# Retention followed by two feed-forward layers: four chunks ahead of the feed-forward part in place of five

### What does this kernel compute?

```python
# retention: batch 2, 8 heads, 768 tokens, head size 64
gamma = 1.0 - 2.0 ** (-5.0 - np.arange(H))
for t in range(S):
    state = gamma * state + outer(k[t], v[t])
    y[t] = scale * q[t] @ state
x = y as [1536 tokens, 512]
# two feed-forward layers, 512 -> 2048 -> 512
h = x @ w_in;  x = softplus(h) @ w_out
h = x @ w_in2; out = (h * clip(h + 3, 0, 6) / 6) @ w_out2
```

### What does the change do?

Chunk 4's state update and read-out move from ahead of the first token tile into slot 0 of it; its scores stay ahead, but are written to the PSUM banks of the interleaved chunks and wait for the remainder of x of chunk 2. The splits of weight slots 0 to 2 move from the turns of chunks 2 to 4 to those of chunks 1 to 3, and the loads of these slots are issued one chunk earlier. Inside the tile the loads keep their order and their waits (FIRST + 2 is 6, as EARLY + 1 was).

```diff
--- before.py
+++ after.py
@@ -42,7 +42,7 @@
 
 WARM_UP = 8
 FIRST = TB // C
-EARLY = FIRST + 1
+EARLY = FIRST
 CHUNKS = B * NC
 LOW = 12
 HIGH = NF - LOW
@@ -259,7 +259,7 @@
                 load_weights(n, n % 2)
 
             def load_qk(g):
-                if g >= EARLY + 1:
+                if g >= FIRST + 2:
                     sp.wait_ge(scores_done, 2 * (g - 2 + 1))
                     if (g - 2) % NC:
                         sp.wait_ge(q_dec_ready, states(g - 2))
@@ -285,19 +285,19 @@
             load_kv(1)
             load_qk(2)
             load_kv(2)
+            next_weights(0)
             load_qk(3)
-            next_weights(0)
             load_kv(3)
+            next_weights(1)
             load_qk(4)
             load_kv(4)
-            next_weights(1)
+            next_weights(2)
             load_qk(5)
             load_kv(5)
-            next_weights(2)
             for f in range(NF - AHEAD):
-                if EARLY + 1 + f < CHUNKS:
-                    load_qk(EARLY + 1 + f)
-                    load_kv(EARLY + 1 + f)
+                if FIRST + 2 + f < CHUNKS:
+                    load_qk(FIRST + 2 + f)
+                    load_kv(FIRST + 2 + f)
                 next_weights(f + AHEAD)
             with sp.Fori(NF // 2, LAYERS * NF // 2) as turn:
                 n = turn * 2
@@ -381,8 +381,8 @@
             act.preload_act_table_set("natural_log_exp_and_others")
             for g in range(EARLY):
                 round_x(g)
-                if g >= 2:
-                    split_hi(g - 2, g % 2, g - 2)
+                if g >= 1:
+                    split_hi(g - 1, (g - 1) % 2, g - 1)
             act.wait_ge(hidden_free, 2)
             step(0, 0, 0)
             step(1, 1, 0)
@@ -483,10 +483,10 @@
                     mask_scores(g + 1)
                 renew_state(g)
                 rest_of_x(g)
-                if g >= 2:
-                    split_lo(g - 2, g % 2, g - 2)
+                if g >= 1:
+                    split_lo(g - 1, (g - 1) % 2, g - 1)
+            mask_scores(EARLY)
             step(0, 0, 0)
-            mask_scores(EARLY)
             step(1, 1, 0)
             for f in range(NF - 2):
                 g = EARLY + f
@@ -508,7 +508,9 @@
                 pe.wait_ge(*landed(g, 0))
                 if g >= 2:
                     pe.wait_ge(probs_ready, 2 * (g - 1))
-                if g >= EARLY:
+                if g == EARLY:
+                    pe.wait_ge(x_ready, g - 1)
+                if g > EARLY:
                     pe.wait_ge(x_ready, g)
                     pe.wait_ge(state_ready, updates(g - 1))
                 for a in range(PAIRS):
@@ -603,20 +605,19 @@
             pe.wait_ge(zeroed, 2)
 
             score(0)
-            for g in range(FIRST):
+            for g in range(EARLY):
                 score(g + 1)
                 renew(g)
                 read_out(g)
-            renew(FIRST)
-            read_out(FIRST)
 
             first_tile = slice(0, TB)
             pe.wait_ge(x_ready, FIRST)
+            pe.wait_ge(state_ready, updates(FIRST - 1))
             to_hidden(0, 0, first_tile, 0)
             to_hidden(0, 0, first_tile, 1)
             for f in range(NF):
                 g = EARLY + f
-                if g < CHUNKS:
+                if f > 0 and g < CHUNKS:
                     score(g)
                 if f + 2 < NF:
                     to_hidden(0, 0, first_tile, f + 2)
```

### Where does the old version spend its time?

The page is one execution under the profiler, slowest core; times in us unless marked ns, Lnnn a source line. Parts: engine busy times, 40 slices in busy tenths (PEclk is TensorE's granted clock), DMA queues, the critical chain, the costliest instruction groups (busy, mean ns, idle before and its releaser), DMA issues.

```text
span 585.4 us, 7535 instructions
## 1 busy us (share of the span) xinstructions
PE 576.6 (98%) x2864; PEld 477.7 (82%) x2864; DVE 252.7 (43%) x392; ACT 179.4 (31%) x261; POOL 34.0 (6%) x32
## 2 busy tenths in 40 slices
PE   7899999999999999999999999999999999999997
PEld 6788888888788888788888888888888888888886
DVE  3767565552532332655564733232433332433332
ACT  1263434452534332655554401110310110310112
POOL 2624330000000000000000000000000000000000
PEclk8999999999999999999999999999999999999999
DMA  8746352231000000033223000000100000100001
GB/s 312 274 136 213 123 184 73 75 105 37 0 1 0 1 0 0 1 107 107 76 103 109 0 1 0 1 0 1 72 0 0 0 0 0 72 0 0 0 0 72
DMA packets 11971, 33.05 MB, mean 56 GB/s; under 512 B 1456, under 2 KB 1456, under 8 KB 11952
## 3 DMA queue, kind: packets, MB, share of 16 engines
q1 hardware_dynamic: 11952, 32.78, 16.1%
HBM read 29.63 MB, written 3.15 MB: 56 GB/s over the span
## 4 chain that ended last, share of the span: by engine, by line
PE 96%; ACT 1%; DMA 1%; DVE 1%; issue 0%; SPq 0%; DVEq 0%
PE psum L567 30%; PE psum L568 29%; PE psum L569 29%; PE psum L555 2%; PE psum L517 2%; PE psum L533 2%; PE psum L547 1%; DMA qk_lead<-qk_in 1%; ACT lin L362 0%; DVE lin L444 0%; ACT lin L360 0%; DVE probs_lead L414 0%; SPq L268 0%; ACT lin L358 0%; ACT w_low L344 0%
## 5 line engine op out<-in xcount | busy, mean ns | idle before, releaser
L567 PE MATMUL psum<-x_hi,w_low 128*128 (+1 forms) x288 | 113.2, 393 | 0.2
L567 PE MATMUL psum<-g_hi,w_low 128*128 128x512 f32 x288 | 112.9, 392 | 0.0
L569 PE MATMUL psum<-x_hi,w_low 128*128 (+1 forms) x288 | 112.1, 389 | 0.0
L568 PE MATMUL psum<-x_lo,w_low 128*128 (+1 forms) x288 | 112.1, 389 | 0.0
L569 PE MATMUL psum<-g_hi,w_low 128*128 128x512 f32 x288 | 112.1, 389 | 0.0
L568 PE MATMUL psum<-g_lo,w_low 128*128 128x512 f32 x288 | 112.1, 389 | 0.0
L364 ACT ACTIVATE lin<-psum,three 128x512 f32<-128x512 f32 x48 | 33.1, 691 | 217.2 <-PE psum L569 208.3
L447 DVE SCALAR_TENSOR_TENSOR lin<-lin,psum 128x512 f32<-128x512 f32 x48 | 33.0, 687 | 115.8 <-ACT lin L364 115.8
L444 DVE SCALAR_TENSOR_TENSOR lin<-psum,lin 128x512 f32<-128x512 f32 x48 | 33.1, 689 | 110.5 <-ACT lin L362 110.5
L567 PEld LDWEIGHTS psum<-x_hi,w_low 128*128 128x128 f32 x288 | 54.1, 188 | 13.1 <-DVE lin L444 1.1
L358 ACT ACTIVATE lin<-psum 128x512 f32<-128x512 f32 x48 | 28.8, 600 | 116.6 <-PE psum L569 116.5
(11 more groups left out here) (56 smaller groups left out, 572.0 us busy)
## 6 DMA issues: line engine op xcount, KB each, us to landing
stage<-weights_in SPq DMA_DIRECT2D x32, 512.0 KB, 3.4
qk<-qk_in SPq DMA_DIRECT2D x16, 256.0 KB, 3.2
kv<-kv_in SPq DMA_DIRECT2D x6, 512.0 KB, 3.3
out_t<-stage SPq DMA_DIRECT2D x12, 256.0 KB, 2.2
qk_lead<-qk_in SPq DMA_DIRECT2D x8, 256.0 KB, 6.2
kv_lead<-kv_in SPq DMA_DIRECT2D x4, 512.0 KB, 7.0
table<-table_in SPq DMA_DIRECT2D x1, 512.0 KB, 5.1
kv<-kv_in SPq DMA_DIRECT2D x2, 256.0 KB, 8.1
```

The lines of the kernel that those rows point to most:

```text
L567: pe.matmul(to, w[0], x[0], start=start, stop=False)
L568: pe.matmul(to, w[0], x[1], start=False, stop=False)
L569: return pe.matmul(to, w[1], x[0], start=False, stop=stop)
```

### How fast was the old version?

| | |
|---|---|
| median of 3 runs | 588.46 us (587.31 to 588.63) |
| the profiled execution: its time, its span | 587.17 us, 585.4 us |
| PE busy, share of the span | 576.6 us, 98% |
| DVE busy, ACT busy, POOL busy | 252.7 us, 179.4 us, 34.0 us |
| chain that ended last | PE 96%, ACT 1%, DMA 1%, DVE 1% |
| PE waits in the first 120 us | 2.3 us for the q, k load of a chunk, 1.7 us for a renewed state, 1.5 us for the first memset |
| first feed-forward matmul starts | at 31.02 us |
| scores of chunk 4, read-out of chunk 4 | 22.20 us, up to 31.08 us |
| on DVE: masking of a chunk, renewal of a state, remainder of a weight slot | 1.28 us, 0.85 us, 1.22 to 2.03 us |

### What happened to the run time?

Change in run time: +9.2%.

The changed kernel takes 642.5 us (median of 4 runs, 640.18 to 643.9) against 588.39 us before: 1.092 times as long, 95% interval 1.0906 to 1.0941. The forecast was 638 us, in a range of 624 to 651.

A forecast was written before the change was run, and what follows sets the result against it. The prediction took TensorE to bound the kernel, so every wait put in front of it is paid in full. It summed 588.5 + 39 + 9 + 2.5 to about 639 us and predicted 638 us, range 624 to 651.

The forecast's parts named there:

- The size of the wait: In six slots of the first tile, TensorE stands still about 6.4 us each after the read-out: 39 us.
- The order on the two engines: In the slot, VectorE reaches chunk 4+f's remainder of x, awaited by the next scores, only behind weight slot f+3's split.
- The clock: Behind each of the six longer waits, the granted clock drops, costing 1 to 2 us each, together 9 us.
- Ahead of the tile: Chunk 4's score waits for chunk 2's remainder; tile starts slightly earlier, 3 us of chunk 4 come later: net +2.5 us.
- The other side of the forecast: Slots' loads run ahead, hiding the weight transfer; only the tile's earlier start is left, about 587 us; faster had chance 0.03.

### Why was the prediction right?

The forecast was 638 us with a chance of 0.95 for slower; 642.5 us was measured, and each term of its sum can be set beside a number.

The main cause of the 54 us is the place of one load. In the loop of loads, weight slot f+3 stands behind the kv load of chunk 6+f, which waits for the read-out of chunk 4+f. The change moved that read-out from the slot before into the same slot and left the load order as it was. With the weight load put ahead of the two chunk loads, and nothing else altered in the changed kernel, it took 591.42 us, 1.0068 times the kernel before. The other way round, with the kv load in the kernel before made to wait for one read-out more, that kernel took 639.61 us. The first shows that the late weight load is needed for the loss, the second that late loads are enough, without moving the chunk.

The size of the wait. The forecast summed transfer, split, three activations, rounding and remainder to 9.4 us from the end of the read-out, against 2.95 us of TensorE's own work, and took six slots: 39 us. Measured were 9.0 us in slot 0 and six waits of together 37.2 us. The small excess lies at the front: the split began 4.60 us after the end of the read-out (48.31 - 43.71), not 4.99 us. What followed was sized right: from the start of the split to the scores 4.42 us, against 4.4 us in the sum.

The order on the two engines. The forecast said that VectorE reaches the remainder of x only behind its split, while its sum went along ScalarE: split, activations, rounding. The sum had the right path and the sentence the wrong engine. In all six slots VectorE had finished its split and stood idle for 0.39 to 1.16 us until ScalarE had rounded x:

```profile
51.78 0.69 DVE L438 TENSOR_TENSOR x_lo<-psum,x_hi 128x512 fp32r<-128x512 f32 x1 [0.39 <-ACT x_hi L350]
```

With ScalarE's and VectorE's order turned round (x first, split after) and the loads left late, the scores had no such wait and the hidden product waited for its weights in their place, 2.8 to 3.3 us in each of the six slots; that kernel took 629.91 us. So the order on the two engines decides which matmul pays and how much, and the load decides that something is paid.

The clock. The forecast added 9 us for slower matmuls behind the six waits. The trace has TensorE busy 14.3 us longer for the same 2864 instructions, with a granted clock of 0.50, the lower level, from 52 to 56 us and again behind each wait. Ahead of the tile an update and read-out took 4.63 us in place of 2.80 (1.63 + 1.71 + 1.29 against 0.89 + 0.89 + 1.02); net, TensorE is busy 1.2 us longer there (23.9 us, against 25.6 us before less the 2.9 us of chunk 4 that moved), and the rest, some 13 us, is 2.2 us in a slot. When TensorE was given matmuls of zeros to do in the waits, 5.1 us in each of six slots, the clock stayed at 1.00 in five of the six, the kernel took 630.19 us and was 12 us faster for doing 30.4 us of additional work. With the fill twice as long the clock was 1.00 from 30 us on, and TensorE's busy time without the fill was 576.5 us, that of before. The mechanism was right and this term was sized about one third too low (9 against 13 us): its measure was the 3 us at 0.50 behind the 2.3 us wait at the start, while behind a wait of 6 us the lower clock met over 4 us of work (52.73 to 56.97 us in slot 0).

The Trainium skill says the same in TensorE: Matmul & The Clock Gate, HAM oscillation: a loop in which every turn ends in a wait for a load has its clock throttled again in every turn, so that the cost is paid per turn and not once. This trace agrees, with the drops behind the six waits of 5.9 to 6.5 us.

Ahead of the tile. The forecast gave +2.5 us, as a tile that starts slightly earlier and 3 us of chunk 4 that come later. The tile started later, not earlier: its first matmul at 31.89 us against 31.02. Set against the 1.7 us wait that is gone, the new waits are 2.4, 1.4 and 0.3 us, net 2.4 us; the clock drop of 1.2 us net stood in no term, and the first wait was 0.5 us longer (2.8 against 2.3 us), which is scatter: in the kernel before with its later loads made late, whose start is the same, it was 3.5 us. The kernel with the weight loads first is about 4 us slower than the one before (1.3 us of that is a longer first wait in its profile, 3.6 against 2.3 us). The wait of 2.4 us comes from the PSUM bank that chunk 4's scores share with chunk 2's read-out (with other banks it was gone, for 0.6 us elsewhere); the earlier split on VectorE made it about 0.9 us longer (with the split back in its old place it was 1.5 us).

The total is closer than its terms. Against the profiles the waits in the slots were 2 us too high, the clock behind them 4 us too low and everything else 1.6 us too low (4.1 against 2.5 us); that the first of these hid a third of the other two is luck.

The other side of the forecast, that the weight loads would run ahead and leave 587 us, did not occur, but it names what the change needed. With the weights first and the score of chunk 4 moved behind the read-out of chunk 3, the four-chunk arrangement took 587.16 us, 0.9988 of the kernel before with an interval of 0.9975 to 1.0001: at best a tie. The tile starts 3.9 us earlier there (27.15 against 31.02 us), and 3 us of that are given back as chunk work inside it, since TensorE is the bound in both places. The one gain found, 0.9963 (0.9952 to 0.9974), is not of this change: the qk load of chunk 1 issued ahead of the mask table in the kernel before, 585.97 us; where in the kernel it arises the profile does not show.

### What carries over to other kernels?

When work moves to a later stage, every wait in the load queue that names it moves too, and so does whatever stands behind that wait in program order; look at the loads that come after a wait, not only at the one that has it. In a kernel in which one engine is busy 98% of the time, moving its work about can only win the waits that exist (here 1.7 us ahead of the tile and 2.3 us at the start), so list them before changing the order. A wait repeated in every turn costs more than its length: here 6.2 us of waiting brought 2.2 us of slower matmuls with it.

### What did the runs show of the hardware?

- One wait of the same length does not always lower the clock. The 2.4 us in front of the score of chunk 4 were followed by a granted clock of 0.56 (26 to 28 us) in the changed kernel and 0.50 in the one with the short fill, but by 1.00 in three kernels with the same wait (weights first, the turned engine order, the long fill). With the two engines' order turned, one wait of 3.0 us was followed by 1.00 and the other five of much the same length (2.8 to 3.3 us) by 0.50. All twelve waits of 5.9 to 6.5 us, in the changed kernel and in the one before with its loads made late, were followed by 0.50. What separates the short ones the runs do not show, and it makes single profiles differ by about 2 us.
- The 128x1024 subtraction of the split took 1.23 us alone and 2.04 us when it began 0.32 us behind a GpSimd multiplication from SBUF. Three rows, the changed kernel's timeline:

```profile
19.52 1.27 POOL L329 TENSOR_TENSOR q_dec<-qk_lead,table 128x512 f32<-128x512 f32 x1
19.84 2.04 DVE L404 TENSOR_TENSOR w_low<-stage,w_low 128x1024 fp32r<-128x1024 f32 x1 [0.25 <-ACT w_low L344]
...
49.40 1.23 DVE L404 TENSOR_TENSOR w_low<-stage,w_low 128x1024 fp32r<-128x1024 f32 x1 [7.80 <-ACT w_low L344]
```

  In the kernel with the score of chunk 4 moved behind the read-out of chunk 3 the same instruction began first, kept its 1.23 us, and GpSimd's 1.04 us multiplication beside it took 2.08 us:

```profile
21.98 1.23 DVE L404 TENSOR_TENSOR w_low<-stage,w_low 128x1024 fp32r<-128x1024 f32 x1
22.03 2.08 POOL L332 TENSOR_TENSOR aged<-state,table 128x512 f32<-128x512 f32 x1 [0.83 <-DVE state L429]
```

  In these rows the instruction that began second paid, by about the overlap. The Trainium skill, GPSIMD Engine Reference, Specifications, says that the two engines share their SBUF interface and contend where a VectorE instruction has two SBUF inputs; this one has two, and the rows agree. Placing a split where GpSimd is idle would be worth up to 0.8 us of VectorE's time; that wasn't tried.
- A single f32 matmul of 128x128 onto 128 columns shows as two records of together 0.23 us (10.0 us for 44). A fill is to be sized by that and not by the count of records.
